# Unsplit fp32 products with the output weights in the first pass, and another order of the preparation

### What does this kernel compute?

```python
# attention: r, k, v, w of (batch 4, heads 8, seq 768, dim 48), u of (8, 48)
for t in range(S):
    y[:, :, t] = einsum('bhd,bhde->bhe', rt, state + einsum('bhd,bhe->bhde', u[None] * kt, vt))
    state = wt[..., None] * state + einsum('bhd,bhe->bhde', kt, vt)
x = y.transpose(0, 2, 1, 3).reshape(3072, 384)
# first layer, d_ff 2048
h = x @ w_in
g = h * np.clip(h + 3.0, 0.0, 6.0) / 6.0
x = g @ w_out
# second layer, d_ff 1536
xn = x / sqrt(mean(x * x, axis=-1) + 1e-6) * rms_g
a = xn @ w_gate
out = (a * sigmoid(a) * (xn @ w_val)) @ w_out2
```

### Which lines change?

- In pass 0, w_out and g are multiplied as plain fp32, three matmuls a slice, instead of nine of split parts. g of pass 0 isn't split, and is written to four half buffers of `act_g` in turn.
- w_in and w_out are loaded straight into the place of their lo part instead of the ring, and split there. w_up is split by ScalarE and GpSimd ahead of its use in pass 0. w_dn's first eight slices are split by the same two in the last half of pass 0, the other eight in the first half of pass 1, since only pass 1 needs them. VectorE splits none of them.
- ScalarE issues its first weight loads behind group 0's r and k.
- On VectorE, scan, reciprocals and k of groups 0 and 1 both stand ahead of both masks; on TensorE both scores ahead of the outputs. The two reciprocal parts and k of group 2 go into slices 0 to 2 of pass 0, scan and reciprocals of group 3 into slices 3 and 4; steps PREP and INV of group 1 shift by one slice.

```diff
-NPRE = 8
+FIRST_UP = 4
+LATE = 8
...
+        raw_up = raw_mem.enter_context(nc.sbuf_tensor("raw_up", [P, NF1, 2, KT * P], F32))
+        raw_dn = raw_mem.enter_context(nc.sbuf_tensor("raw_dn", [P, NF1, 2, DM], F32))
+        raw_mem.close()
...
-        half_a = {3: [(MEET, 1)], 4: [(PREP, 1)], 5: [(INV1, 1)], 6: [(INV2, 1)],
+        half_a = {3: [(MEET, 1)], 5: [(PREP, 1)], 6: [(INV1, 1), (INV2, 1)],
...
+        def g_raw(f):
+            half = 1 - f // 2 % 2
+            return act_g[:, f % 2, half * (TT // 2):(half + 1) * (TT // 2)]
+        def load_up(eng, f):
+            eng.dma_start(raw_up[:, f, 1, :], w_in[:, f, :]).then_inc(ldUp[f], 16)
...
 ScalarE, start:
-            for n in range(SRING):
-                load_piece(act, n)
+            landed(act, ldR, 0, 2)
+            for f in range(FIRST_UP):
+                load_up(act, f)
+                if f < 2:
+                    load_dn(act, f)
...
+            split_up(0)
             x1_hi(0, 0)
-            for n in range(NPRE // 2):
-                split_hi(n)
+            split_up(1)
+            x1_hi(1, 0)
             copy_keys(1)
-            x1_hi(1, 0)
...
 ScalarE, pass 0:
-                g_hi(0, f)
...
-                if f + AHEAD < NF1:
-                    split_hi(2 * (f + AHEAD))
-                    split_hi(2 * (f + AHEAD) + 1)
+                if f + FIRST_UP < NF1:
+                    split_up(f + FIRST_UP)
+                if f >= LATE:
+                    split_dn(f - LATE)
 ScalarE and GpSimd, pass 1:
+                    if e == 1 and LATE + f < NF1:
+                        split_dn(LATE + f)
...
 VectorE, start:
-            prep_scan(0)
-            keep_last(0)
-            prep_inv(0, 0)
-            prep_inv(0, 1)
-            prep_k(0)
-            prep_scan(1)
-            keep_last(1)
+            for g in range(2):
+                prep_scan(g)
+                for part in range(2):
+                    prep_inv(g, part)
+                prep_k(g)
             dve.wait_ge(const, NCONST)
-            mask_scores(0)
-            prep_inv(1, 0)
-            x1_lo(0, 0)
-            prep_inv(1, 1)
-            prep_k(1)
+            for g in range(2):
+                mask_scores(g)
+            for g in range(2):
+                keep_last(g)
+            for g in range(2):
+                x1_lo(g, 0)
             update_state(0)
             prep_scan(2)
             keep_last(2)
-            mask_scores(1)
-            prep_inv(2, 0)
-            x1_lo(1, 0)
-            prep_inv(2, 1)
             for f in range(NF1):
                 hidden(0, f)
...
-                if f + AHEAD < NF1:
-                    split_lo(2 * (f + AHEAD) + 1)
...
 TensorE:
+            def down_raw(f):
+                pe.wait_ge(s_g, f + 1)
+                pe.wait_ge(ldDn[f], 16)
+                for m in range(KT):
+                    last = pe.matmul(ps_o[m][:, tokens(0)], raw_dn[:, f, 1, m * P:(m + 1) * P], g_raw(f),
+                                     start=f == 0, stop=f == NF1 - 1)
...
-            busy(26)
+            busy(24)
             bonuses(0)
             pe.wait_ge(const, NCONST)
             scores(0)
             keys(0)
             bonuses(1)
-            outputs(0)
-            busy(4)
             pe.wait_ge(s_bonus, PLACED)
             sums(0)
+            busy(4)
             scores(1)
+            outputs(0)
+            outputs(1)
             keys(1)
-            outputs(1)
-            pe.wait_ge(s_kiT, 2)
```

More of the change, by code:

```diff
@@ L73, in sem @@
             return ctx.enter_context(nc.semaphore(name))
+        raw_mem = ExitStack()
+        raw_up = raw_mem.enter_context(nc.sbuf_tensor("raw_up", [P, NF1, 2, KT * P], F32))
+        raw_dn = raw_mem.enter_context(nc.sbuf_tensor("raw_dn", [P, NF1, 2, DM], F32))
+        raw_mem.close()
         w_up = sb("w_up", [P, NF1, 2, KT * P], F32R)
@@ L181, in build @@
         p_sc, p_kt, p_st, p_y = (sem(n) for n in ("p_sc", "p_kt", "p_st", "p_y"))
-        s_whi, s_wloU, s_wloD, s_wlo2 = sem("s_whi"), sem("s_wloU"), sem("s_wloD"), sem("s_wlo2")
+        ldUp = [sem(f"ldUp{f}") for f in range(NF1)]
+        ldDn = [sem(f"ldDn{f}") for f in range(NF1)]
+        s_whiU, s_whiD, s_wloU, s_wloD = (sem(n) for n in ("s_whiU", "s_whiD", "s_wloU", "s_wloD"))
+        s_whi, s_wlo2 = sem("s_whi"), sem("s_wlo2")
         p_up, p_dn = sem("p_up"), sem("p_dn")
@@ L250, in slot_up @@
             return w_x[:, j] if j < NX else w_up[:, j - NX]
-        pieces1 = [[(w_in, i, w_up[:, i]), (w_out, i, w_dn[:, i])] for i in range(NF1)]
         pieces2 = [[] for _ in range(NF1 + 1)]
@@ L261, in build @@
             pieces2[NF1].append(((w_gate, w_val)[j % 2], j // 2, slot_up(j)))
-        order = [p for ps in pieces1 + pieces2 for p in ps]
+        order = [p for ps in pieces2 for p in ps]
         number = {}
         for n, (src, f, _) in enumerate(order):
[L265 to L269, removed]
+            number["gate" if src is w_gate else "val" if src is w_val else "out", f] = n
+        span2, at = [], 0
         for ps in pieces2:
@@ L274, in lo_taken, with g_of @@
         def lo_taken(eng, n):
[L276 to L283, removed]
+            if n >= 0:
+                eng.wait_ge(s_wlo2, n + 1)
+        def g_raw(f):
+            half = 1 - f // 2 % 2
+            return act_g[:, f % 2, half * (TT // 2):(half + 1) * (TT // 2)]
+        def g_of(e, f):
+            return g_raw(f) if e == 0 else act_g[:, f % 2, tokens(e)]
         def weights_used(eng, n):
@@ L302, in x_par, with load_dn @@
             return v if dt is F32R else v.bitcast(dt)
+        def load_up(eng, f):
+            eng.dma_start(raw_up[:, f, 1, :], w_in[:, f, :]).then_inc(ldUp[f], 16)
+        def load_dn(eng, f):
+            eng.dma_start(raw_dn[:, f, 1, :], w_out[:, f, :]).then_inc(ldDn[f], 16)
         def load_piece(eng, n):
@@ L395, in _ @@
             sp.dma_start(rms_s[:, :], rms_g).then_inc(ldG, 16)
+            landed(sp, ldR, 1, 2)
+            sp.dma_start(u_b[:, :], u.partition_broadcast(P)).then_inc(ldU, 16)
+            load_rkn(2)
             load_dec(2)
             load_rk(2)
-            sp.dma_start(u_b[:, :], u.partition_broadcast(P)).then_inc(ldU, 16)
-            load_rkn(2)
+            for f in range(FIRST_UP, FIRST_UP + 2):
+                load_up(sp, f)
+                load_dn(sp, f - 2)
             load_dec(3)
+            load_rkn(3)
             load_rk(3)
-            load_rkn(3)
             for s in range(NF1):
-                for n in range(2 * s + SRING, 2 * s + SRING + 2):
-                    if n < NPIECE1 + SRING - SLAG:
-                        lo_taken(sp, n - SRING)
+                if s + FIRST_UP + 2 < NF1:
+                    load_up(sp, s + FIRST_UP + 2)
+                if s + FIRST_UP < NF1:
+                    load_dn(sp, s + FIRST_UP)
+                if s >= NF1 - 4:
+                    for n in range(2 * (s - NF1 + 4), min(2 * (s - NF1 + 4) + 2, SRING - SLAG)):
                         load_piece(sp, n)
@@ L456, in split_hi, with split_up, split_dn @@
                 ahead = n + SRING - SLAG
-                if n >= NPIECE1 and ahead < len(order):
+                if ahead < len(order):
                     lo_taken(act, ahead - SRING)
                     load_piece(act, ahead)
+            def split_up(f):
+                act.wait_ge(ldUp[f], 16)
+                act.activation(w_up[:, f, 0, :], raw_up[:, f, 1, :], ACT.Copy).then_inc(s_whiU, 1)
+            def split_dn(f):
+                act.wait_ge(ldDn[f], 16)
+                act.activation(w_dn[:, f, 0, :], raw_dn[:, f, 1, :], ACT.Copy).then_inc(s_whiD, 1)
             def fill_bonus(g, part):
@@ L500, in g_hi @@
                 act.wait_ge(s_g, e * NF1 + f + 1)
-                need(act, p_dn, e * NF1 + f - GRING + 1)
+                if e > 1:
+                    act.wait_ge(p_dn, e * NF1 + f - GRING + 1)
                 act.activation(gs[:, f % GRING, 0, tok], act_g[:, f % 2, tok], ACT.Copy).then_inc(s_ghi, 1)
@@ L603, in _ @@
                     copy_keys(0)
+            split_up(0)
             x1_hi(0, 0)
-            for n in range(NPRE // 2):
-                split_hi(n)
+            split_up(1)
+            x1_hi(1, 0)
             copy_keys(1)
-            x1_hi(1, 0)
-            for n in range(NPRE // 2, NPRE):
-                split_hi(n)
+            for f in range(2, FIRST_UP):
+                split_up(f)
             for f in range(NF1):
@@ L615, in _ @@
                         attention(phase, g, 0)
-                g_hi(0, f)
-                if f < 2:
-                    fill_bonus(2, f)
-                if f + AHEAD < NF1:
-                    split_hi(2 * (f + AHEAD))
-                    split_hi(2 * (f + AHEAD) + 1)
+                if f + FIRST_UP < NF1:
+                    split_up(f + FIRST_UP)
+                if f in (1, 2):
+                    fill_bonus(2, f - 1)
+                if f >= LATE:
+                    split_dn(f - LATE)
```

(77 more changed lines are left out.)

### What does the profiler show before the change?

How to read it: one execution, slowest core, us unless ns; L and a number is a source line. 1 busy time by engine, 2 the same in 40 slices (tenths; PEclk the granted TensorE clock), 3 DMA queues, 4 the chain that set the end, 5 groups by cost and what they waited for, 6 DMA issues and landing times.

```text
span 965.2 us, 17627 instructions
## 1 busy us (share of the span) xinstructions
PE 936.8 (97%) x7112; PEld 787.7 (82%) x7112; DVE 546.8 (57%) x793; ACT 363.8 (38%) x772; POOL 304.5 (32%) x250
## 2 busy tenths in 40 slices
PE   7688999999999999999999999999999999999998
PEld 6678988888888888888788888888888888888887
DVE  7798996766667666522595363373373363364332
ACT  3465554445345434434555223223222313222222
POOL 5676555544545454423452001001101102101000
PEclk8699999999999999999999999999999999999999
DMA  8654442233224222102332010001001001000000
GB/s 217 214 148 131 130 114 76 70 96 93 59 71 121 68 59 76 36 5 85 119 96 73 1 34 34 1 16 51 0 1 67 1 1 66 1 1 33 1 1 33
DMA packets 32929, 60.22 MB, mean 62 GB/s; under 512 B 6096, under 2 KB 19920, under 8 KB 32848
## 3 DMA queue, kind: packets, MB, share of 16 engines
q1 hardware_dynamic: 26816, 50.89, 18.0%
q10 hardware_dynamic: 6032, 8.20, 2.9%
HBM read 47.46 MB, written 9.44 MB: 59 GB/s over the span
## 4 chain that ended last, share of the span: by engine, by line
PE 85%; DVE 5%; ACT 3%; issue 3%; POOL 2%; DMA 1%; SPq 0%; ACTq 0%; DVEq 0%; POOLq 0%
PE acc L1003 32%; PE bank L987 11%; PE bank L989 11%; PE bank L988 11%; PE pair L988 5%; PE pair L987 5%; PE pair L989 5%; PE pair L1094 2%; ACT att L469 1%; PE pair L1041 1%; DVE cum L644 1%; DVE ki L668 1%; PE pair L1070 1%; DVE act_g L726 1%; PE bank L1062 1%
## 5 line engine op out<-in xcount | busy, mean ns | idle before, releaser
L1003 PE MATMUL acc<-gs,w_dn 128*128 128x512 f32 (+1 forms) x1656 | 378.8, 375 | 1.3 <-POOL gs L883 1.3
L1003 PEld LDWEIGHTS acc<-gs,w_dn 128*128 128x128 f32 x1656 | 292.6, 189 | 55.8 <-POOL gs L883 1.5
L883 POOL TENSOR_TENSOR gs<-act_g,gs 128x512 fp32r<-128x512 f32 (+1 forms) x112 | 135.1, 1207 | 236.7 <-ACT gs L502 236.5
L987 PE MATMUL bank<-xs,w_up 128*128 128x512 f32 (+1 forms) x480 | 179.9, 375 | 10.5 <-DVE state L692 3.0
L988 PE MATMUL bank<-xs,w_up 128*128 128x512 f32 (+1 forms) x480 | 178.3, 371 | 0.0
L989 PE MATMUL bank<-xs,w_up 128*128 128x512 f32 (+1 forms) x480 | 178.2, 371 | 0.0
L726 DVE SCALAR_TENSOR_TENSOR act_g<-act_u,bank 128x512 f32<-128x512 f32 (+1 forms) x112 | 68.1, 608 | 130.4 <-ACT act_u L495 129.4
L796 DVE TENSOR_TENSOR act_u<-act_u,bank 128x512 f32<-128x512 f32 x72 | 49.5, 688 | 151.3 <-ACT act_u L560 151.3
L495 ACT ACTIVATE act_u<-bank,half 128x512 f32<-128x512 f32 (+1 forms) x112 | 69.8, 623 | 129.2 <-PE bank L989 129.1
L987 PEld LDWEIGHTS bank<-xs,w_up 128*128 128x128 f32 x480 | 92.0, 192 | 27.8 <-DVE state L692 4.0
L564 ACT ACTIVATE gs<-act_g 128x512 fp32r<-128x512 f32 x72 | 45.5, 632 | 157.7 <-DVE act_g L802 157.7
(11 more groups left out here) (115 smaller groups left out, 1108.5 us busy)
## 6 DMA issues: line engine op xcount, KB each, us to landing
rkt<-in_rkT SPq DMA_DIRECT2D x48, 192.0 KB, 3.6
rkn<-in_rkN SPq DMA_DIRECT2D x22, 384.0 KB, 3.9
val<-in_valN SPq DMA_DIRECT2D x22, 256.0 KB, 3.1
dec<-in_decT SPq DMA_DIRECT2D x48, 97.5 KB, 2.4
x<-x_dram SPq DMA_DIRECT2D x6, 768.0 KB, 4.7
x_dram<-xo SPq DMA_DIRECT2D x5, 768.0 KB, 4.1
out<-xo SPq DMA_DIRECT2D x5, 768.0 KB, 3.3
raw<-in_w_out ACTq DMA_DIRECT2D x17, 192.0 KB, 2.4
```

The costliest lines, as they stand in the source:

```text
L883: pool.tensor_tensor(gs[:, f % GRING, 1, tok], act_g[:, f % 2, tok], gs[:, f % GRING, 0, tok].bitcast(F32), ALU.subtract).then_inc(s_glo, 1)
L987: pe.matmul(dst, w_hi, x_hi, start=first, stop=False)
L1003: last = pe.matmul(ps_o[m][:, tok], w[:, wp, m * P:(m + 1) * P], gs[:, f % GRING, xp, tok], start=f == 0 and a == 0, stop=f == nf - 1 and ...
```

### What were the times without the change?

| | us |
|---|---|
| median of 3 runs | 967.14 |
| lowest, highest | 965.78, 967.78 |
| the profiled execution's own time | 967.0 |
| its span | 965.2 |
| TensorE busy (share of the span) | 936.8 (97%) |
| VectorE busy | 546.8 (57%) |
| ScalarE busy | 363.8 (38%) |
| GpSimd busy | 304.5 (32%) |
| mean granted TensorE clock | 0.988 |

### What did the forecast say?

VectorE was taken to bound the first pass, TensorE after the change. From 967.1 us, 10.5 came off for that pass and 1 was given back in the second: 957.6 us predicted (as stated), range 953.5 to 963.

### What happened to the run time?

Run time went down by 1.1%.

| | before | changed |
|---|---|---|
| median | 966.57 us (965.78 to 967.78) | 956.50 us (953.81 to 957.08) |
| ratio | | 0.9890, 95% interval 0.9878 to 0.9902 |
| the profiled execution | 967.0 us | 953.81 us |

The changed kernel is 10.1 us faster. Timed a second time, the changed kernel took 955.77 us against 966.71 (ratio 0.9890, 0.9875 to 0.9906). Its eight executions lie between 953.81 and 957.08 us.

What follows compares the result with a forecast made beforehand.

Steps and rivals of the forecast that it cites:

- VectorE bounds the pass: First pass of the hidden layer, about 28 to 86 us: VectorE sets the pace, busy 52.0 of 58 us, TensorE 46.0.
- its 12 subtractions (11.6 us) are the price: VectorE, first pass: removing 12 subtractions for w_dn takes away 11.6 us, at a mean of 963 ns.
- bound by TensorE: First pass after the change: TensorE needs about 50 us, VectorE about 44, so TensorE sets the pace.
- the sum: First pass: VectorE 52.0 - 11.6 + 4, TensorE 46 + 4; end near 22.5 + 50 + 3 = 75.5 us.
- The earlier start: Ahead of the first pass: first up product near 22 to 23 us instead of 28.4, 5 to 6 us earlier.
- The unsplit product: TensorE, first pass: about 1.3 us a slice against 1.08 for nine split products, at most 4 us added over 16 slices.
- that shorter chain: First pass: ScalarE and GpSimd lose the split of g, shortening the chain to the output product; no size given.
- The lead at the end of the pass: End of the first pass: near 75.5 us instead of 86, about 10.5 us earlier.
- What pass 1 gives back: Second pass: about 1 us lost to eight splits on ScalarE and on GpSimd, the latter busy 21.6 of 38 us.
- The clock as the way to end slower: TensorE's clock at half over the whole first pass: kernel about 978 us; chance of any slower result 0.04.
- its 75 us: First pass at half clock: output products 2.6 us a slice, up products 2.1, stated as 75 us with other work.

### Why was the prediction right, and where its parts were not?

The prediction was 957.6 us; 956.5 was measured. The main cause of the 10.1 us is VectorE's load in the first pass: in the kernel before, TensorE was busy only 46.0 of the 58 us of that pass while VectorE was busy 52.0, and 12 subtractions for w_dn were 11.6 us of it. With these alone left out, the kernel before took 960.5 us instead of 966.7: 6.2 us, over half of the whole gain. In the profiles TensorE's waits for VectorE's act_g and state between 20 and 100 us are 11.4 us in the kernel before and 1.8 in the changed one. With 12 of the kind put back into the changed kernel (7.5 us of VectorE, each with a wait of VectorE for itself), it took 959.5 us instead of 955.8 to 956.5. By these medians one microsecond of VectorE's time there is worth 0.4 to 0.5 us of the kernel, both ways: 6.2 of 11.6, and 3.0 to 3.8 of 7.5. The profiled executions of the two, which start alike, lie further apart, 5.7 us, so the adding side is known only roughly.

Step by step:

- **That VectorE bounds the pass, and that its 12 subtractions (11.6 us) are the price: right**, by both runs just named. That the pass would then be "bound by TensorE" was only half right. From 22.5 to 75.8 us TensorE is busy 48.4 of 53.3 us (the sum had 50) and VectorE 46.9 (the sum had 44), and putting subtractions back still costs time, so VectorE still sets part of the pace.
- **The earlier start, 5 to 6 us: seen, but it is not what it was taken for.** The first up product starts at 22.56 instead of 28.40 us, 5.8 us earlier. But the new order alone leaves the kernel at 966.9 us (ratio 1.0004, 0.9995 to 1.0012), because TensorE then waits 4.4 us for GpSimd's lo of the third slice's w_up and later 3.4 us for its rd. Pieces of w_dn ahead of that w_up are not the reason: with them left out the wait was still 3.9 us, since group 2's rd, which needs VectorE's scan, stands ahead of it in GpSimd's program. With all the rest of the change in place, the old order costs just 1.6 to 2.4 us. What the start gives is mostly idle time moved, since the preparation of groups 2 and 3 has to be done in the pass instead. The sum counted the 5 to 6 us in full.
- **The unsplit product, taken as a cost of at most 4 us on TensorE: the price per slice was right, the sign of the whole was not.** A slice takes 1.30 instead of 1.08 us, as worked out from the warm-up products, 3.5 us in 16 slices. Yet with the split product put back (w_up standing in for w_out's weights) the kernel took 958.1 us, 1.6 to 2.3 us more, with waits of 2.1 us for GpSimd's part of g and 1.7 us for rd. The time saved on GpSimd and ScalarE and in the chain is worth more than TensorE's 3.5 us; which of these it is was not taken apart. The prediction named that shorter chain and gave it no number.
- **The lead at the end of the pass, 10.5 us: too small for the profiled executions.** The lead in the last slice of the pass is 13.9 and 12.4 us in two of them. In pass 1's ninth slice it is still 13.2 and 11.6. The prediction let the old pass end at 86 us, but its second pass began at 88.2; the pass shrank from 59.8 to 51.0 us where the sum had 57.6 to 53.
- **What pass 1 gives back, about 1 us: the size agrees, the cause is not shown.** The lead falls from 14.5 to 13.2 us between pass 1's first and ninth slice (13.0 to 11.6 in the second profile). Without the eight late splits the kernel took 954.7 instead of 955.8 us, with overlapping intervals, and its lead still fell from 13.2 to 12.4. With only the 12 subtractions left out of the kernel before, the lead does not fall in this stretch (6.1 and 6.1). So in the profiles the late splits account for 0.5 of the 1.3 us, and the rest is open.
- **The clock as the way to end slower: did not come.** The mean granted clock over 28.4 to 86 us is 0.97 where it was 0.89 over 28 to 86. Nor is the clock where the gain came from: with more warm-up products the kernel before got a clock of 0.64 and 1.00 in the two 5 us from 25 to 35 instead of 0.50 and 0.58, and took 967.5 us. And at the same mean clock of the whole execution most of the gain is still there: at 0.991 the changed kernel took 956.7 to 957.1 us (three executions) and the kernel before 965.3 to 967.2 (six, median 965.7); at 0.993 it was 956.3 (one) against 965.4 to 965.8 (seven). That is 8.7 to 9.3 us. The price that the prediction put on this danger was too low: its 75 us are 16 slices of 2.6 and 2.1 us, products alone, without the rest of TensorE's work in the pass that it names.

That the total came within 1.1 us is partly luck. The start was counted in full where it is worth 1.6 to 2.4 us, and the unsplit product as a cost where the switch is worth 1.6 to 2.3; the first error, some 3 to 4 us, and the second, some 6 us, have opposite signs.

The three parts measured one at a time, 6.2 us for the subtractions, 1.6 to 2.4 for the order and 1.6 to 2.3 for the product, come to 9.4 to 10.9 us, with 10.1 measured. That they add up so well is no law: the first was taken off the old kernel, the others off the new one, and the order measured on the old kernel gave 0. Taken off the old kernel one behind the other they add up too: 6.2 us for the 12 subtractions, 2.5 for the order (with four of GpSimd's subtractions left out), and the 1.5 to 2.2 us that are then left for product and loads together. What remains untested is the moved loads themselves (weights straight to where they stay instead of through ten buffers) apart from the product.

### What carries over to other kernels?

When an engine other than TensorE fills a stage, count its microseconds in that stage first. Here work that could be skipped or done later there was worth about half its busy time, and more than what the dearer form of the product cost TensorE. An earlier start of a stage is worth only what the engines that bound the stage can use. Before adding it to the sum, ask what else must be ready (here the third weight slice, behind the next group's attention work in GpSimd's program). A part that is worth nothing alone can be worth something once another bound is gone, so take parts off the new kernel as well as adding them to the old one.

### What did the runs show of the hardware?

**VectorE and GpSimd hold each other up.** A subtraction of 128x384 took 963 ns on average in the kernel before and 628 when put back into the changed kernel (there with the same operand twice); the shortest were 487 and 489 ns. GpSimd was no less busy there, 41.5 of 53.3 us (78%) against 41.3 of 58 (71%), so why the mean fell is open. One pair of the kernel before shows two such instructions at once:

```profile
45.23 1.00 POOL L877 TENSOR_TENSOR w_up<-raw,w_up 128x384 fp32r<-128x384 f32 x1
45.31 1.33 DVE L733 TENSOR_TENSOR w_dn<-raw,w_dn 128x384 fp32r<-128x384 f32 x1
```

VectorE's ends at 46.64, 0.41 us after GpSimd's end at 46.23. The Trainium skill says why (SBUF — State Buffer, section "Who interferes with whom"): a VectorE instruction with two SBUF inputs contends with a GpSimd instruction that reads SBUF. The trace agrees: 1.33 us here against 0.49 for the shortest. Twelve of the shortest would be 5.8 us, so about half of the 11.6 us may have been waiting for GpSimd; this is an estimate. It also goes the other way. In the changed kernel GpSimd's rd took 1.19 us:

```profile
26.77 1.19 POOL L951 TENSOR_TENSOR rd<-rkt,cum 112x512 f32<-112x512 f32 x1
```

With a subtraction of VectorE put in just behind its start, it took 1.59, and the subtraction its shortest time:

```profile
26.78 1.59 POOL L957 TENSOR_TENSOR rd<-rkt,cum 112x512 f32<-112x512 f32 x1
26.85 0.49 DVE L900 TENSOR_TENSOR spare<-raw_dn 128x384 fp32r<-128x384 f32 x1
```

**The start and its clock differ between executions of the same program.** The changed kernel and the one with g and w_dn swapped in pass 1 have the same program up to the first pass. Their first act_g starts at 24.84 and 27.52 us. TensorE's windows 20 to 30 us, the changed kernel first:

```profile
20.00:25.00 5.00, 3.85 (x70) 1.00 1.07 268
25.00:30.00 5.00, 3.67 (x24) 1.00 1.02 278
```

```profile
20.00:25.00 5.00, 3.77 (x92) 0.50 1.06 259
25.00:30.00 5.00, 5.00 (x25) 0.50 1.08 259
```

One is granted the full 2.4 GHz, the other 1.2. From 15 to 20 us TensorE had been busy 4.6 us in the first (clock 0.66) and 3.8 in the second (0.50). The clock is not all of the distance: 0.6 us of it are there when VectorE masks group 1 (19.21 and 19.77 us), 2.2 at the first up product (22.56 and 24.72). Of the 2.7 us between their starts, 1.3 are left in slice 15 (leads of 13.9 and 12.6 us); the rest is made up in the pass. A spread of some 3 us between the executions of one kernel is of this size, though that it comes from there was not tested.
